# The first tile's tap weights and running sum are placed in PSUM, and the warm-up starts two operations later

**Profiler page.** The page is one execution under the profiler, slowest core; times in us unless marked ns, Lnnn a source line. Parts: engine busy times, 40 slices in busy tenths (PEclk is TensorE's granted clock), DMA queues, the critical chain, the costliest instruction groups (busy, mean ns, idle before and its releaser), DMA issues.

```text
span 1300.8 us, 19218 instructions
## 1 busy us (share of the span) xinstructions
PE 1265.8 (97%) x6376; PEld 1094.9 (84%) x6376; DVE 892.6 (69%) x1337; ACT 728.7 (56%) x1331; POOL 391.9 (30%) x301
## 2 busy tenths in 40 slices
PE   2999999999999999999999999999999999999998
PEld 2788888888888888888877899999999999999998
DVE  8887787778877787778854655665555655665554
ACT  2354344444444344444445777777777777777776
POOL 5700000000000000000213555555555555555555
PEclk8999999999999999999999999999999999999999
DMA  8311110101011110100110100011101100011100
GB/s 233 125 59 37 49 47 32 54 30 54 24 54 45 39 54 24 54 30 24 57 49 25 50 23 27 36 36 36 36 24 36 36 22 26 36 36 36 36 1 25
DMA packets 16501, 57.29 MB, mean 44 GB/s; under 512 B 1636, under 2 KB 5346, under 8 KB 16352
## 3 DMA queue, kind: packets, MB, share of 16 engines
q1 hardware_dynamic: 16480, 57.01, 12.7%
HBM read 38.13 MB, written 18.87 MB: 44 GB/s over the span
## 4 chain that ended last, share of the span: by engine, by line
PE 91%; DVE 6%; issue 2%; ACT 1%; DMA 1%; SPq 0%; DVEq 0%; ACTq 0%
PE up L703 52%; PE acc L742 14%; PE acc L741 7%; PE acc L720 3%; PE acc L718 3%; PE acc L719 3%; PE acc L721 3%; PE acc L722 3%; DVE gl L581 1%; DVE mixed L504 1%; DVE hid L572 1%; PE acc L738 1%; DVE tap_b L500 1%; DVE tap_a L500 1%; PE up L749 1%
## 5 line engine op out<-in xcount | busy, mean ns | idle before, releaser
L328 POOL TENSOR_TENSOR gl<-hid,gh 128x512 fp32r<-128x512 f32 x256 | 329.3, 1287 | 259.0 <-ACT gh L431 259.0
L703 PE MATMUL up<-xT,w1h 128*128 128x512 f32 x1152 | 386.0, 389 | 0.0
L607 DVE SCALAR_TENSOR_TENSOR hid<-up,turns 128x512 f32<-128x512 f32 x256 | 176.9, 691 | 237.8 <-ACT turns L420 231.5
L703 PE MATMUL up<-xT,w1l 128*128 128x512 f32 x768 | 298.9, 389 | 0.0
L395 ACT ACTIVATE gh<-hid 128x512 fp32r<-128x512 f32 x192 | 121.4, 633 | 260.4 <-DVE hid L572 260.4
L703 PE MATMUL up<-xT,w2h 128*128 128x512 f32 x768 | 260.5, 393 | 3.0 <-DVE outs L548 3.0
L703 PEld LDWEIGHTS up<-xT,w1h 128*128 128x128 f32 x1152 | 216.2, 188 | 45.2
L420 ACT ACTIVATE turns<-up 128x512 int32<-128x512 f32 x256 | 154.3, 603 | 156.5 <-PE up L703 156.4
L572 DVE TENSOR_TENSOR hid<-hid,up 128x512 f32<-128x512 f32 x192 | 131.8, 686 | 103.0 <-PE up L703 101.5
L703 PE MATMUL up<-xT,w2l 128*128 128x512 f32 x512 | 201.4, 393 | 0.0
L321 POOL TENSOR_TENSOR w2l<-raw,w2h 128x512 fp32r<-128x512 f32 x8 | 13.2, 1655 | 590.4 <-ACT w2h L345 590.4
(11 more groups left out here) (82 smaller groups left out, 1585.1 us busy)
## 6 DMA issues: line engine op xcount, KB each, us to landing
xs<-in_x_dram SPq DMA_DIRECT2D x14, 960.0 KB
first_mlp_out<-outs SPq DMA_DIRECT2D x16, 768.0 KB, 3.3
xT<-first_mlp_out SPq DMA_DIRECT2D x16, 768.0 KB, 4.2
out_dram<-outs SPq DMA_DIRECT2D x16, 384.0 KB, 2.3
raw<-in_moe_w_out_dram SPq DMA_DIRECT2D x1, 1536.0 KB, 7.3
tapw<-in_weight_gen_dram SPq DMA_DIRECT2D x1, 1456.0 KB, 11.4
raw<-in_moe_w_out_dram SPq DMA_DIRECT2D x3, 384.0 KB, 8.6
raw<-in_moe_w_in_dram SPq DMA_DIRECT2D x4, 256.0 KB, 4.7
```

Of the source, the lines that this page charges most:

```text
L328: nc.gpsimd.tensor_tensor(gl[:, r, :], hid[:, r, :], gh[:, r, :], ALU.subtract).then_inc(lo2, 1)
L607: nc.vector.scalar_tensor_tensor(hid[:, r, :], up[:, f % 4, :], QUARTER, turns[:, f % 2, :], op0=ALU.add, op1=ALU.subtract).then_inc(frac_ ...
L703: ins = nc.tensor.matmul(dst, w, xT[:, parity, part, :], start=n == 0, stop=n == len(passes) - 1)
```

**Starting point.**

| | us |
|---|---|
| time, median of 3 runs (1303.27 to 1304.48) | 1304.37 |
| the profiled execution's own time | 1302.94 |
| its span | 1300.8 |
| TensorE matmul busy in it | 1265.8 (97%) |
| VectorE busy | 892.6 (69%) |
| ScalarE busy | 728.7 (56%) |
| GpSimd busy | 391.9 (30%) |

**Reference program.**

```python
w = np.exp(weight_gen - weight_gen.max(-1, keepdims=True))
w = w / (w.sum(-1, keepdims=True) + 1e-09)             # (2, 4096, 8, 7)
# x_unf: for each token itself and the six before it, heads of 24 columns
out = np.einsum('bshk,bskhg->bshg', w, x_unf)
x = out.reshape(8192, 192)
x = (1 / (1 + np.exp(-(x @ w_gate))) * (x @ w_val)) @ w_out   # d_ff 1536
h = x @ w_in                                                   # d_ff 2048
return (h * np.cos(h)) @ w_out2
```

**Patch.** For tile 0 the weights `prob` are written twice, first to a bank of PSUM (`prob_first`) and then to SBUF, and GpSimd reads the SBUF copy and waits for it. The products of tile 0 read their weights from PSUM. The running sum is kept in PSUM (`mixed_first`), so that each sum has one operand in PSUM and one in SBUF; the last sum writes `mixed` in SBUF. Some waits on `att` are less strict. The first warm-up waits for `att` 10 instead of 8.

```diff
@@ -33,7 +33,7 @@
 WOC = CH * D
 SLOT = 4 * CW + WOC
 ATT_OPS = 18
-WARM_AT = 8
+WARM_AT = 10
 WARM_UP = (14, 6)
 TWO_PI = 2.0 * math.pi
 INV_2PI = 1.0 / TWO_PI
@@ -104,9 +104,14 @@
         up = ctx.enter_context(nc.psum_tensor("up", [P, 4, N], F32))
         acc = ctx.enter_context(nc.psum_tensor("acc", [P, TJ, N], F32))
 
-        def tap_weights(k):
-
-            return prob[:, :, k].rearrange("p (j h) -> p j h", j=TJ).unsqueeze(3) \
+
+
+        prob_first = up[:, 0, 0:HT * TAPS].rearrange("p (a k) -> p a k", k=TAPS)
+        mixed_first = acc[:, 0:2, :].rearrange("p b n -> p (b n)").rearrange("p (j n) -> p j n", j=TJ)[:, :, 0:D]
+
+        def tap_weights(k, weights=prob):
+
+            return weights[:, :, k].rearrange("p (j h) -> p j h", j=TJ).unsqueeze(3) \
                 .to_broadcast([P, TJ, HEADS, GROUP])
 
         def heads(ap):
@@ -142,6 +147,7 @@
         halo_zero = sem("halo_zero")
         consts = sem("consts")
         shared_taps = sem("shared_taps")
+        prob_copied = sem("prob_copied")
         ident_set = sem("ident_set")
         max_done = sem("max_done")
         shifted = sem("shifted")
@@ -297,7 +303,7 @@
 
             pool.wait_ge(x_in[0], 48)
             pool.wait_ge(halo_zero, 4)
-            pool.wait_ge(att, 4)
+            pool.wait_ge(prob_copied, 1)
             for n, k in enumerate((TAPS - 2, TAPS - 1)):
                 nc.gpsimd.tensor_tensor(heads(shared[n]), heads(xs[:, 0, k:k + TJ, :]), tap_weights(k),
                                         ALU.mult).then_inc(shared_taps, 1)
@@ -505,7 +511,7 @@
 
                 if not (isinstance(t, int) and t == o == 0):
 
-                    dve.wait_ge(att, done + (12 if isinstance(t, int) and t == 0 and o == 13 else o))
+                    dve.wait_ge(att, done + o)
                 if o == 0:
                     ins = nc.vector.tensor_reduce(tsum[:, :], rows, AX.X, ALU.add)
                 elif o == 1:
@@ -664,15 +670,33 @@
             shift(0, slice(0, EARLY))
             dve.wait_ge(exp_done, 1)
             dve.wait_ge(halo_zero, 4)
-            for o in range(12):
-                if o == 4:
-                    dve.wait_ge(x_in[0], 48)
+            for o in range(3):
                 mix_op(0, 0, o)
-            mix_op(0, 0, 13)
+            dve.wait_ge(att, 3)
+            normal = tsum[:, :].unsqueeze(2).to_broadcast([P, HT, TAPS])
+            nc.vector.tensor_tensor(prob_first, tapw[:, 0:HT, :], normal, ALU.mult).then_inc(att, 1)
+            nc.vector.tensor_tensor(prob[:, :, :], tapw[:, 0:HT, :], normal, ALU.mult).then_inc(prob_copied, 1)
+
+            def first_product(dst, k):
+                nc.vector.tensor_tensor(heads(dst), heads(xs[:, 0, k:k + TJ, :]), tap_weights(k, prob_first),
+                                        ALU.mult).then_inc(att, 1)
+
+            def first_add(dst, src):
+                nc.vector.tensor_tensor(dst, mixed_first, src, ALU.add).then_inc(att, 1)
+
+            dve.wait_ge(x_in[0], 48)
+            dve.wait_ge(att, 4)
+            first_product(mixed_first, 0)
+            first_product(tap_a[:, :, :], 1)
+            for k in range(2, TAPS - 2):
+                dve.wait_ge(att, 2 * k + 2)
+                first_product((tap_a if k % 2 else tap_b)[:, :, :], k)
+                first_add(mixed_first, (tap_b if k % 2 else tap_a)[:, :, :])
+            dve.wait_ge(att, 12)
+            first_add(mixed_first, tap_b[:, :, :])
             dve.wait_ge(att, 13)
             dve.wait_ge(shared_taps, 3)
-            nc.vector.tensor_tensor(mixed[:, :, 0:D], mixed[:, :, 0:D], shared[0],
-                                    ALU.add).then_inc(att, 4)
+            nc.vector.tensor_tensor(mixed[:, :, 0:D], mixed_first, shared[0], ALU.add).then_inc(att, 4)
             mix_op(0, 0, 17)
             transposed_lo(0, 0, 2, 3)
             step1(0, 0, 0)
```

**Predicted.** Tile 0's mixing was taken to set the first MLP product; it would end near 19.6 instead of 28.9 us, but ScalarE's split leaves 5.7 us. Off 1304.37 that gives 1298.7 us, range 1296.3 to 1301.6.

**After the run.** Run time stayed within half a per cent, down by 0.3%.

| | before | after |
|---|---|---|
| time, median of 11 runs each, us | 1304.48 | 1300.08 |
| lowest and highest | 1302.05 to 1305.82 | 1298.43 to 1303.06 |
| the profiled execution's own time | 1302.94 | 1298.96 |
| its span | 1300.8 | 1296.7 |
| VectorE busy in it | 892.6 | 885.4 |

The ratio of the times is 0.997, with a 95% interval of 0.9961 to 0.9979. The change saves about 4.4 us.

The account below looks back on a forecast made before the run.

Parts of the forecast that it names:

- VectorE's first product of the MLP: VectorE, start of the first MLP: its first product starts about 6.3 us earlier than at 35.62 us.
- the collision needs two SBUF operands: Tile 0's mixing on VectorE beside GpSimd: operations of 1.9 to 2.5 us fall to about 0.95 with one operand in PSUM.
- GpSimd works all the time in the second MLP: Second MLP: beside constant GpSimd work, vector operations that read PSUM stay at 0.68 to 0.69 us for 512 columns.
- PSUM operands as dear as the collision: Tile 0, strongest way to the other side: PSUM operands cost 2 us each, transposes come later, time about 1305.5 us.
- The end of the mixing: Tile 0 on VectorE: nine operations of 0.97 us from 9.6, last sum and copy, ending near 19.6 instead of 28.9 us.
- the warm-up held the transposes: TensorE: warm-up starts at about 15.5 us and its 5.7 us hold the transposes until 21.2, 7.8 us earlier than 28.97.
- ScalarE's order swallows part of the gain: ScalarE splits the second block of weights before the first sigmoid, which therefore starts only 5.7 us earlier than at 34.39.
- the landing of the second block of weights: Before ScalarE's split: transfers go on until about 25.7 us, so its six pieces (3.0 us) end near 28.7.
- VectorE is disturbed about as long as before: VectorE's fully busy stretch: GpSimd's later blocks move forward by less, so the disturbance lasts about as long as before.

**Why the prediction was nearly right, and what it missed.**

**The forecast in short.** It said that vector operations of tile 0 take 2 us because they read two operands from SBUF beside GpSimd, that with one in PSUM they fall to 0.95, that the mixing then ends 9 us earlier, that only 5.7 us reach the end because ScalarE must first split the second block of weights, and that the time falls from 1304.4 to 1298.7 us, within 1296.3 to 1301.6. Measured: 1304.48 to 1300.08, a gain of 4.4.

**The main cause.** The change takes 8.35 us out of the mixing of tile 0, which set the start of the MLP: it ends at 20.56 us instead of 28.91. After that the start is set by something else: ScalarE waits until 27.64 us for the second block of weights, splits it, and starts the first sigmoid of the MLP at 30.56 instead of 34.39. VectorE's first product of the MLP follows 4.45 us earlier than before (6.3 was forecast), VectorE gives back 0.55 by the end of tile 1's mixing, and TensorE, which is busy for 559.7 of the 560 us from 80 to 640 in both kernels, keeps the rest: 3.9 us at the end of tile 1's mixing, 4.1 in the profiled spans, 4.4 in the medians. No run moved the warm-up alone. In the kernel before, ScalarE's work on `xT`, behind which it starts the split, was over 2.6 us after the transposes began (31.58 against 28.97); in the kernel after, with TensorE's clock up, it was over 1.7 us after they began (23.35 against 21.63). So by estimate up to 0.9 us of the gain could have been had from the warm-up, without PSUM.

**That the collision needs two SBUF operands: right.** With the weights and the sum in PSUM every product and sum of tile 0 takes 0.95 to 0.97 us. With only the sum moved, the sums took 0.95 to 0.97 us and the products, still with both operands in SBUF, up to 2.30 in the same stretch. With everything in SBUF and GpSimd made to wait for the end of tile 0's mixing before it makes the low parts of the weights, the operations fell from 2.45 to 0.96 us when GpSimd stopped, under DMA traffic of 352 GB/s before that moment and 312 behind it. The Trainium skill says the same in "SBUF — State Buffer", section "Who interferes with whom": a VectorE instruction with two SBUF inputs contends with a GpSimd instruction that reads SBUF, one with at most one SBUF input does not unless it is in a two-port mode, and DMA contends with neither. The three runs agree, with the numbers above. One reading that the forecast leant on was too strong: it said that GpSimd works all the time in the second MLP, and it is busy for 332 of the 630 us from 660 to 1290 (53%). That vector operations with one operand in PSUM stay at 0.68 to 0.69 us on average there still fits. Reading and writing PSUM in one operation cost nothing extra (0.96 us for `acc<-acc,tap_a`), so the way in which the forecast could have failed, PSUM operands as dear as the collision, did not come about.

**The end of the mixing: 1 us too early.** The sum put it at 19.6 us; it came at 20.56. x landed 0.2 us later in that execution, and the last copy took 1.23 us instead of the 0.29 that the profile before shows. It has one SBUF operand; but before, GpSimd was idle when it ran (from 27.8 us), and now it was not (15.45 to 22.4). In the run with GpSimd held back the copy took 0.29 again. The same section of the Trainium skill has the exception: copies and tensor-scalar operations can use a two-port mode, and then they contend. The row agrees, and alone the copy is quick enough for such a mode: 256 columns in 0.29 us, where a product of 224 columns takes 0.39; no run shows the mode itself. The `tensor_scalar` of tile 1 fits as well: 1.17 us beside GpSimd in the kernel after, 0.18 for the same operation of tile 0 without it. None of this was on the path, since the warm-up held the transposes until 21.6 us, as forecast (21.2).

**That ScalarE's order swallows part of the gain: right.** With only the running sum in PSUM, the mixing ended 3.15 us later than with the whole, and the time was the same, 1300.28 us, with the first sigmoid at 30.61 us instead of 30.56. With the first sigmoid moved ahead of the split and the rest of the change in place, the first product came at 25.64 us instead of 31.17 and the time fell to 1297.89.

**The term that was mis-sized** is the landing of the second block of weights, which ScalarE splits before the first sigmoid: forecast 25.7 us, measured 27.64. That is 1.9 us, and it turned the forecast 5.7 earlier at the sigmoid into 3.83. The 25.7 was where the DMA traffic of the kernel before stops. Two things were wrong with it. A consumer sees a transfer some time after its traffic ends; in the kernel whose third block was fetched later, the traffic in 40 slices of 22 to 32 us

```profile
GB/s 291 189 246 197 166 171 179 213 197 127 175 163 199 206 169 71 22 0 0 0 0 0 16 90 156 246 385 369 303 123 148 123 172 295 385 393 262 139 115 148
```

stops by 26.25 us, and ScalarE starts at 26.67. And the moment varies from execution to execution, as x's landing does. I first held that the third block, which is now issued at 22.47 us instead of 27.86, slows the second down. With it issued only after the second had landed, the second came at 26.67 us, 0.4 earlier once the earlier x of that execution is taken off, and the time was 1299.61: no difference that the interval shows. That reason does not explain the 1.9 us. It may explain a part: over five executions the second block came the later behind x, 17.1 to 18.3 us, the earlier the third was issued. By estimate 0.2 us of the 1.9 is x (9.84 against 9.61), 0.4 is the time from the end of the traffic to ScalarE's start, 0.4 to 0.7 may be the third block (17.8 against 17.4 and 17.1), and the rest stays open.

**That VectorE is disturbed about as long as before: right in the main.** From its first product of the MLP until GpSimd's last low part VectorE had GpSimd at work beside it for 19.9 us before (35.62 to 55.49) and 20.4 after (31.17 to 51.58). The 0.55 us that it gave back is the `tensor_scalar` of tile 1, 1.17 instead of 0.61 us. Two other runs suggest how much hangs on it: with GpSimd made to wait for tile 0's mixing in the kernel before it was 23.8 us and the time 1302.2, although the first product came as early as in the changed kernel (31.09 us); with the sigmoid moved ahead of the split it was 25.5 us, and of 5.4 us won at the second product 2.2 were left at the end. That GpSimd's share is the cause was not tested by itself.

**The clock.** The warm-up, two operations later, now runs straight into the transposes. In the kernel before TensorE idled 5.65 us between the two, the granted clock in the next 2.1 us was 0.50, which is 1.2 GHz, and the transposes took 1.12 and 1.06 us; in the kernel after they took 0.60 each. In exchange TensorE idled 2.73 us before its third hidden block. The windows of the kernel after (busy time, instructions, granted clock, DMA share, GB/s) show what followed:

```profile
31.00:33.00 2.00, 1.09 (x3) 0.71 0.99 363
33.00:35.00 2.00, 2.00 (x6) 0.50 0.31 131
35.00:37.00 2.00, 1.93 (x8) 0.93 0.00 0
```

For 2 us TensorE ran at 1.2 GHz, 6 multiplications where 33 to 35 us of the kernel before held 11. This was off the path: with only the running sum in PSUM TensorE began its projections 3 us later (27.38 against 24.37) and did not idle before the third hidden block, the clock stayed at 1.00 from 31 to 37 us, and yet the last operation of tile 1's mixing came at 62.96 us instead of 62.82 and the time was the same (1300.28). With the warm-up started three operations later still, the clock stayed at 1.00 from 32 to 36 us too, and the time was not better (1301.32, interval of the ratio 0.9961 to 0.9987).

**What to carry to other kernels.**

Where VectorE and GpSimd work at once on SBUF, look at each vector operation's operands: putting one of two in PSUM brought 1.9 to 2.45 us back to 0.95 here, and GpSimd's own products from 2.26 to 1.52. Having shortened a stage, ask what the stage behind it waits for next: here the running sum in PSUM, with the weights left in SBUF, gave the whole gain, and the rest of the saved time waited for a transfer in front of ScalarE's queue. Read the landing of a transfer with a margin of 1 to 2 us, and check what a faster start makes GpSimd's later work collide with.

**What the runs showed of the hardware that I had not expected.**

- The two engines seem to take turns. In the kernel before, VectorE's operations of tile 0 lasted about as long as the GpSimd operation beside them: 2.18 us beside GpSimd's 2.26, 2.45 beside 2.41, 1.91 beside 1.98. Such a turn is about 0.3 us shorter than the two alone (0.96 + 1.52, 0.96 + 1.81 and 0.96 + 1.27 us). So the length of GpSimd's operation seems to set what VectorE pays, more than the size of VectorE's own. This is a reading of the rows: no run varied the size of GpSimd's operations, and where products and sums alternated between two and one SBUF operands a product paid as little as 0.1 us (1.03).
- A copy of 128x256 takes 0.29 us alone and 0.79 to 1.39 beside GpSimd, and a `tensor_scalar` of only 128x32 takes 0.18 us alone and 0.61 to 1.26 beside it, though both read one operand. The `reciprocal` (0.35) and the `tensor_reduce` (0.38) of the same size do not change.
- The landing of x scattered over the profiled executions: 9.04 to 10.14 us where VectorE waited for it, and by 8.71 in one where it did not. Readings of a single execution near the start carry an error of about 1 us for that reason.
- The second block of weights landed 17.1 to 18.3 us after x in the five runs in which ScalarE waited for it (26.13 against 9.04 at the least, 26.97 against 8.71 at the most).
